# Queries and keys transposed together, the halves made from PSUM, and value products placed before the scores

### What is the reference?

```python
# q, k, v: (2, 8, 768, 64) f32; centroids: (8, 16, 64) f32
q_n = q / (norm(q) + 1e-06); k_n = k / (norm(k) + 1e-06); c_n = centroids / (norm(centroids) + 1e-06)
q_assign = argmax(einsum('bhsd,hcd->bhsc', q_n, c_n), axis=-1)
k_assign = argmax(einsum('bhsd,hcd->bhsc', k_n, c_n), axis=-1)
mask = q_assign[:, :, :, None] == k_assign[:, :, None, :]
scores = matmul(q, k.transpose(0, 1, 3, 2)) / sqrt(64)
scores = where(mask, scores, -1000000000.0)
attn = exp(scores - max(scores)); attn = attn / (sum(attn) + 1e-09)
x = matmul(attn, v)                       # 16 heads of 768 x 64
# then: x as (1536, 512), a top-1 mixture of 8 experts (512 -> 1024 -> 512),
# and a dense layer 512 -> 2048 -> 512 with a piecewise square between
```

### What does the change do?

Queries and keys of a head are loaded side by side, so that one transposition of a 128x128 piece gives q on the lower 64 partitions and k on the upper 64. ScalarE makes the high half from PSUM (with a scale that differs between the partitions), and VectorE makes the low half from PSUM. Three transfers and a copy on GpSimd spread the halves over the four places of the score products. The cluster scores use full 128-row operands with the two sets of centroids stacked. They and their labels move from slot 5 to slot 4. The one-hot transposition moves from slot 1 to slot 0, and in each slot the value products stand before the scores.

```diff
-    raw = place("raw", [P, 2, 2 * QT, D], F32, early)
-    halves = place("halves", [P, 2 * QT, 2 * D], F32R, early)
+    raw = place("raw", [P, 2, QT, 2 * D], F32, early)
+    qscale = place("qscale", [P, 1], F32, early)
...
-            def move_keys(h):
+            def spread_halves(h):
 
                 u = h % 2
+                low = qk_t[:, u, B2:B2 + QT, :].bitcast(F32)
+                high = qk_t[:, u, B1:B1 + QT, :].bitcast(F32)
+                sp.wait_ge(low_done, 2 * (h + 1))
+                sp.dma_start(qk_t[D:, u, A1:A1 + QT, :].bitcast(F32), low[0:D]).then_inc(q_low, 16)
                 sp.wait_ge(ct_done, h + 1)
-                sp.dma_start(qk_t[0:D, u, B2:B2 + QT, :].bitcast(F32), qk_t[D:, u, B1:B1 + QT, :].bitcast(F32)).then_inc(keys_low, 16)
-                sp.wait_ge(keys_low, 16 * (h + 1))
-                sp.dma_start(qk_t[D:, u, B1:B1 + QT, :].bitcast(F32), qk_t[0:D, u, B1:B1 + QT, :].bitcast(F32)).then_inc(keys_high, 16)
-
-            move_keys(0)
+                sp.wait_ge(b2_done, h + 1)
+                sp.dma_start(high[0:D], high[D:]).then_inc(k_high, 16)
+                sp.wait_ge(q_low, 16 * (h + 1))
+                sp.dma_start(low[0:D], low[D:]).then_inc(k_low, 16)
...
-                pool.tensor_copy(cst[:, u, 0, 2 * NC:3 * NC], cen_t[:, 0, c])
-                pool.tensor_copy(cst[0:D, u, 1, 2 * NC:3 * NC], cen_t[0:D, 1, c])
-                pool.tensor_copy(cst[:, u, 2, 3 * NC:4 * NC], cen_t[:, 0, c])
-                pool.tensor_copy(cst[0:D, u, 3, 3 * NC:4 * NC], cen_t[0:D, 1, c]).then_inc(cst_done, 1)
+                pool.tensor_copy(cst[:, u, :, 2 * NC:4 * NC].rearrange("p j (a c) -> p j a c", a=2), cen_t[:, :, :, c])\
+                    .then_inc(cst_done, 1)
...
-                pool.wait_ge(opa_done, 4 * h + 2)
-                pool.tensor_copy(qk_t[0:D, u, A2:A2 + QT, :], qk_t[0:D, u, A1:A1 + QT, :]).then_inc(b2_done, 1)
+                pool.wait_ge(high_done, 2 * (h + 1))
+                pool.tensor_copy(qk_t[0:D, u, A1:A1 + 2 * QT, :].rearrange("p (a t) n -> p a t n", a=2),
+                                 qk_t[0:D, u, B1:B1 + QT, :].unsqueeze(1).broadcast_to([D, 2, QT, P]))\
+                    .then_inc(b2_done, 1)
...
-            def copy_operand(h, b, u, first, bank=7):
-
-                if not first and b < 2:
-                    act.wait_ge(s_done, QT * (h - 2) + HALF * (b + 1))
-                act.wait_ge(tr_done, 4 * h + b + 1)
-                t = (A1, B1)[b // 2] + HALF * (b % 2)
+            def high_halves(h, b, u, first, bank=7):
+
+                if not first and b == 0:
+                    act.wait_ge(s_done, QT * (h - 1))
+                act.wait_ge(tr_done, 2 * h + b + 1)
+                t = B1 + HALF * b
                 act.activation(qk_t[:, u, t:t + HALF, :].rearrange("p t n -> p (t n)"), x_bank[bank], ACT.Copy,
-                               scale=QSCALE if b < 2 else 1.0).then_inc(opa_done, 1)
+                               scale=qscale[:, 0:1]).then_inc(high_done, 1)
 
             def copy_onehot(h, j, u):
 
                 act.wait_ge(oh_tr, h + 1)
+                act.wait_ge(k_low, 16 * (h + 1))
...
+            def low_halves(h, b, u, bank=7):
+
+                dve.wait_ge(high_done, 2 * h + b + 1)
+                hi, lo = (qk_t[:, u, t + HALF * b:t + HALF * (b + 1), :].rearrange("p t n -> p (t n)") for t in (B1, B2))
+                dve.scalar_tensor_tensor(out=lo, in0=x_bank[bank], scalar=qscale[:, 0:1], in1=hi.bitcast(F32),
+                                         op0=ALU.mult, op1=ALU.subtract).then_inc(low_done, 1)
...
+                    if s in (2, 3) and ahead >= 2:
+                        low_halves(h + 2, s - 2, u)
 
                     for t in range(2):
                         dve.wait_ge(pth_done, 2 * (QT * h + s) + t + 1)
                         dve.tensor_tensor(p_t[:, s % 2, 1, t], pt_ps[:, t], p_t[:, s % 2, 0, t].bitcast(F32),
                                           ALU.subtract).then_inc(ptl_done, 1)
 
-                        if s == 5 and ahead >= 2:
+                        if s == 4 and ahead >= 2:
...
-            def operands(h, b, free, tiles=range(HALF), bank=7):
-
-                if b % 2 == 0:
-                    pe.wait_ge(halves_done, 2 * h + b // 2 + 1)
+            def operands(h, b, i, u, free, bank=7):
+
+                if b == 0:
+                    pe.wait_ge(qk_in[u], 32 * (i + 1))
                 if free:
                     pe.wait_ge(*free)
-                for n in tiles:
-                    last = tr(x_bank[bank][:, n * P:(n + 1) * P], halves[:, HALF * b + n, :].bitcast(F32), ident[:])
-                if HALF - 1 in tiles:
-                    last.then_inc(tr_done, 1)
+                for n in range(HALF):
+                    last = tr(x_bank[bank][:, n * P:(n + 1) * P],
+                              raw[:, u, HALF * b + n, :], ident[:])
+                last.then_inc(tr_done, 1)
 
             def cluster_scores(h, u):
 
 
-                pe.wait_ge(opa_done, 4 * h + 4)
+                pe.wait_ge(low_done, 2 * (h + 1))
                 pe.wait_ge(cst_done, h + 1)
                 for a in range(2):
                     cols = slice(2 * NC * (1 - a), 2 * NC * (1 - a) + 4 * NC)
-                    for j, (rows, t) in enumerate(((P, A1), (D + NC, A1), (P, B1), (D + NC, B1))):
-                        tiles = qk_t[0:rows, u, t + a * HALF:t + (a + 1) * HALF, :].rearrange("p t n -> p (t n)")
-                        last = mm(ct_ps, cst[0:rows, u, j, cols], tiles, start=(a == 0 and j == 0),
-                                  stop=(a == 1 and j == 3))
+                    for j, (part, t) in enumerate(((0, B1), (1, B1), (0, B2))):
+                        tiles = qk_t[:, u, t + a * HALF:t + (a + 1) * HALF, :].rearrange("p t n -> p (t n)")
+                        last = mm(ct_ps, cst[:, u, part, cols], tiles, start=(a == 0 and j == 0),
+                                  stop=(a == 1 and j == 2))
...
+                    pe.wait_ge(q_low, 16 * (h + 1))
+                    pe.wait_ge(k_low, 16 * (h + 1))
+                    pe.wait_ge(k_high, 16 * (h + 1))
...
-            def attend(h, u, first, ahead):
+            def attend(h, i, u, first, ahead):
                 un = 1 - u
                 for s in range(QT):
                     if s in (2, 3) and ahead >= 2:
-                        operands(h + 2, BATCH_OF[s], {2: (oh_done, 2 * h + 4),
-                                                      3: (opa_done, 4 * h + 10)}[s])
-                    if s == 1 and ahead >= 1:
-                        onehots(h + 1, (opa_done, 4 * h + 9) if ahead >= 2 else None)
-                    if s == 5 and ahead >= 2:
+                        operands(h + 2, s - 2, i + 1, u, {2: (oh_done, 2 * h + 4), 3: (low_done, 2 * h + 5)}[s])
+                    if s == 4 and ahead >= 2:
                         cluster_scores(h + 2, u)
                     transpose_probs(h, s, first)
-                    if s == 5 and ahead >= 2:
+                    if s == 4 and ahead >= 2:
                         cluster_rows(h + 2)
-                    if s == 0 and ahead >= 2:
-                        operands(h + 2, 0, (cl_done, CL_PH * (h + 1) + 2))
+                    if s == 0 and ahead >= 1:
+                        onehots(h + 1)
                     if s == 1 and not first:
                         outputs_back(2 * h - 1, h - 1, un)
                     if s == 4:
-
-                        if ahead >= 2:
-                            operands(h + 2, 3, (opa_done, 4 * h + 11), (0,))
                         outputs_back(2 * h, h, u, first)
-                        if ahead >= 2:
-                            operands(h + 2, 3, None, (1, 2))
+                    if s > 0:
+                        prob_values(h, s - 1, u, first)
+                    elif not first:
+                        prob_values(h - 1, QT - 1, un, False)
                     if s < 2:
                         scores(h, 4 + s, u, first)
                     elif ahead >= 1:
                         scores(h + 1, s - 2, un, False)
...
-                    if s > 0:
-                        prob_values(h, s - 1, u, first)
-                    elif not first:
-                        prob_values(h - 1, QT - 1, un, False)
```

More of the change, by code:

```diff
@@ L67 @@
 OHW = P
-BATCH_OF = {0: 0, 2: 1, 3: 2, 4: 3}
-FIRST_BANKS = ((4, 5, 6, 7), (4, 5, 6, 4))
+FIRST_BANKS = ((4, 5), (6, 4))
 SPREAD = 2 * (BH - 2)
@@ L139, in build @@
     onehot = place("onehot", [P, HALF, OHW], F32, early)
-    cen_t = place("cen_t", [P, 2, P], F32R, early)
+    cen_t = place("cen_t", [P, 2, 2, P], F32R, early)
     back_w = place("back_w", [P, 2, BACK], F32, early)
@@ L155, in build @@
     rsum = place("rsum", [P, 2, QT], F32, small)
-    cst = place("cst", [P, 2, 4, 6 * NC], F32R, small)
+    cst = place("cst", [P, 2, 2, 6 * NC], F32R, small)
     ct_sb = place("ct_sb", [P, GW], F32, small)
@@ L210, in build @@
```

(110 more changed lines are left out.)

### Where does the old version spend its time?

The page is one execution under the profiler, slowest core; times in us unless marked ns, Lnnn a source line. Parts: engine busy times, 40 slices in busy tenths (PEclk is TensorE's granted clock), DMA queues, the critical chain, the costliest instruction groups (busy, mean ns, idle before and its releaser), DMA issues.

```text
span 903.1 us, 13721 instructions
## 1 busy us (share of the span) xinstructions
PE 818.7 (91%) x4330; PEld 681.2 (75%) x4331; DVE 493.9 (55%) x768; ACT 376.1 (42%) x761; POOL 355.2 (39%) x394
## 2 busy tenths in 40 slices
PE   4999999999999924899997997998999999999995
PEld 3788888888888713787786786786888888878884
DVE  4677777777777861344372462434445544554442
ACT  3788888888788600211212111222223322232221
POOL 6435654455532053488763863767200100010001
PEclk9999999999999965999999998999999999999998
DMA  3334433311122047879975984968000000000001
GB/s 100 92 101 143 119 93 96 116 52 44 44 61 85 26 163 226 252 243 351 342 262 170 340 273 145 339 238 272 3 1 1 35 12 1 1 36 12 1 1 46
DMA packets 48947, 111.52 MB, mean 123 GB/s; under 512 B 7056, under 2 KB 13200, under 8 KB 47888
## 3 DMA queue, kind: packets, MB, share of 16 engines
q1 hardware_dynamic: 27216, 57.78, 19.9%
q0 software_dynamic: 17408, 48.26, 16.1%
q10 hardware_dynamic: 4288, 5.03, 2.1%
HBM read 98.45 MB, written 6.32 MB: 116 GB/s over the span
## 4 chain that ended last, share of the span: by engine, by line
PE 71%; ACT 8%; DVE 7%; issue 5%; DMA 5%; POOL 2%; ACTq 1%; DVEq 0%; POOLq 0%
PE ps L1361 14%; PE ps L1348 14%; PE ps L1308 9%; PE ps L1288 8%; PE ps L1138 6%; DMA x_in<-sorted_rows 5%; DVE coef L983 4%; PE ps L1124 3%; PE ps L1093 3%; PE ps L1154 3%; PE ps L1125 2%; PE ps L1152 2%; ACT qk_t L561 2%; PE ps L1080 2%; ACT prob L572 2%
## 5 line engine op out<-in xcount | busy, mean ns | idle before, releaser
L356 POOL TENSOR_TENSOR weights<-staging,weights 128x2048 fp32r<-128x2048 f32 x34 | 156.7, 4621 | 33.2 <-DMA weights<-in_moe_w 25.6
L1361 PE MATMUL ps<-weights,g_t 128*128 128x512 f32 x576 | 143.1, 397 | 2.2 <-DVE g_t L1052 2.2
L1348 PE MATMUL ps<-y_t,weights 128*128 128x512 f32 x576 | 141.3, 395 | 0.0
L1361 PEld LDWEIGHTS ps<-weights,g_t 128*128 128x128 f32 x576 | 107.3, 188 | 28.9 <-DVE g_t L1052 3.7
L862 DVE TENSOR_TENSOR p_t<-ps,p_t 128x384 fp32r<-128x384 f32 x192 | 99.0, 551 | 53.8 <-ACT p_t L598 51.3
L1348 PEld LDWEIGHTS ps<-y_t,weights 128*128 128x128 f32 x576 | 108.2, 188 | 25.7
L1308 PE MATMUL ps<-weights,h_t 128*128 x456 | 114.6, 409 | 4.3 <-issue 4.3
L1288 PE MATMUL ps<-weights,x_t 128*128 x456 | 111.0, 400 | 2.0 <-DVE x_t L977 1.7
L534 POOL DMA_INDIRECT out<-y_sb,token_u x12 | 11.6, 970 | 247.5 <-ACT y_sb L732 245.4
L1308 PEld LDWEIGHTS ps<-weights,h_t 128*128 128x128 f32 x456 | 88.0, 196 | 25.1 <-issue 6.3
L1288 PEld LDWEIGHTS ps<-weights,x_t 128*128 128x128 f32 x456 | 85.5, 191 | 20.4 <-issue 2.6
(11 more groups left out here) (149 smaller groups left out, 1090.5 us busy)
## 6 DMA issues: line engine op xcount, KB each, us to landing
weights<-in_moe_w POOLq DMA_DIRECT2D x32, 1024.0 KB, 8.2
staging<-in_moe_w SPq DMA_DIRECT2D x32, 1024.0 KB, 5.4
qk_t<-qk_t SPq DMA_DIRECT2D x32, 192.0 KB, 2.6
x_in<-sorted_rows ACTq DMA_DIRECT2D x19, 258.0 KB, 5.0
weights<-in_moe_w_in POOLq DMA_DIRECT2D x4, 1024.0 KB, 8.1
staging<-in_moe_w_in SPq DMA_DIRECT2D x4, 1024.0 KB, 5.6
staging<-in_moe_w_out SPq DMA_DIRECT2D x4, 1024.0 KB, 6.0
weights<-in_moe_w_out POOLq DMA_DIRECT2D x4, 1024.0 KB, 7.0
```

The lines of the kernel that those rows point to most:

```text
L356: pool.tensor_tensor(weights[:, unit % 2, 1, c * CHUNK:(c + 1) * CHUNK], staging[:, n % 2, :], hi.bitcast(F32), ALU.subtract).then_inc(w_r ...
L1348: last = mm(ps[:, 4 + n % 2, :], wi[:, a, k, f * P:(f + 1) * P], y_ts[g % 2][:, b, k, :], start=(k == 0 and j == 0), stop=(k == KC - 1 and ...
L1361: last = mm(ps[:, t, :], g_t[:, n % 2, a, t * P:(t + 1) * P], wo[:, b, f, :], start=(f == 0 and j == 0), stop=(f == FC2 - 1 and j == 2))
```

### How long did it take before?

| | |
|---|---|
| median of 3 runs | 904.04 us (901.72 to 904.79) |
| profiled execution, its own time | 904.8 us |
| its span in the profile | 903.1 us |
| TensorE matmuls busy | 818.7 us, 91% of the span |
| VectorE busy | 493.9 us, 55% |
| ScalarE busy | 376.1 us, 42% |
| GpSimd busy | 355.2 us, 39% |
| share of TensorE in the chain that ended last | 71% |

### Faster or slower?

Run time went up by 2.5%.

The changed kernel takes 925.79 us (919.44 to 929.68, 10 runs) against 904.1 us for the kernel before, run beside it. The ratio is 1.0246, 95% interval 1.0214 to 1.0278: it is slower by 2.5%, where 890 us was forecast.

The account below looks back on a forecast made before the run. TensorE was taken as the attention's bound: 1.2 us saved a head less some 0.3 us of waits, net 0.9 us for 14 heads, is 12.6 us, plus about 1.5 us at the first two heads; forecast 890 us, between 882 and 901.

Parts of the forecast that it names:

- the value products ahead of the scores: Attention slots: the order moves work inside a slot and adds none; scores come about 0.7 us later, absorbed by row maxima.
- The bound: Attention stage: TensorE sets the pace, busy 39.07 of 40 us, against 29.37 for VectorE and 33.70 for ScalarE.
- The saving: TensorE, each head: 0.8 us off operand transpositions and 0.4 us off cluster scores, 1.2 us, all on the chain.
- 0.3 us a head lost to low halves and to labels in slot 4: Slot 5: VectorE's added work makes subtractions late, so TensorE waits some 0.3 us a head.
- VectorE's chain of normalisation, subtractions and labels: Slots 4 and 5: it becomes the bound, costs 1.4 us a head, time 907 us; chance of slower 0.10.
- wait for the outputs in slot 4 already: Slot 4: VectorE already waits there for the outputs' transposition, so the cluster labels are done there; no size given.
- the transfers: Loads and moves between partitions: extra transfer, GpSimd's larger copy and 256-byte pieces have most of a head's time to finish.
- The start: First two heads: they no longer wait for GpSimd's halves, which gives about 1.5 us more.

### Why was the prediction wrong?

**The main cause: the value products ahead of the scores.** A head is done in six slots. The prediction said that this order moves work inside a slot and adds none. That step failed. Two slots of a head, 1 and 4, also transpose the head's outputs on TensorE, into the PSUM bank in which the value products add up. The value products must wait until VectorE has normalised the transposed outputs out of it. In the kernel before, scores stood between. Its timeline of TensorE in slot 1, with the start of slot 2 (outputs' transposition, scores, value products, operands' transposition):

```profile
216.77 0.79 PE L1166 MATMUL ps<-back_w,o_t 128*128 128x80 f32 x6
217.35 0.42 PE L1124 MATMUL ps<-qk_t 128*128 128x384 f32 x1
...
218.24 0.44 PE L1154 MATMUL ps<-p_t,v_s 128*128 128x384 f32 x1
...
219.50 0.55 PE L1080 MATMUL ps<-ident,halves 128*128 128x128 f32 x3 [0.30 <-ACT qk_t L561]
```

The scores cover the normalisation there with 0.89 us of work. In the changed kernel nothing covers it: from the start of the outputs' transposition to the first value product go 1.45 us in slot 4 and 1.58 us in slot 1, and the transposition needs 0.58 us of them. So about 0.9 and 1.0 us are lost. With the scores put first again, and all the rest of the change kept, the kernel took 902.6 us, ratio 1.0008 to the kernel before, against 1.0246 for the change. With scores first in slots 1 and 4 alone it took 904.5 us, so it is these two waits and not scores that come late. That half of the step held: the order cost nothing in the four other slots. With only the order changed in the kernel before, it took 913.0 us, ratio 1.0124.

The Trainium skill, "PSUM — Partial Sum Buffer", section "PSUM bank collisions raise a hardware error", says that two engines at once on one bank and the same 32 partitions are an error even in disjoint columns. By that rule the wait cannot be left out, only covered or moved to another bank. No run here tested it; the trace shows only the wait, marked as 0.66 and 0.68 us of idle time in one head.

**What the order cost was larger than the waits of a head: the clock.** The period, from one head's cluster scores to the next's, rose from 18.39 to 19.62 us. Three of the heads took 21.0 us, 1.4 us more than the others, 4.2 us together. In each of those the granted clock fell to half after the waits of slot 1. Busy time of the changed kernel in stretches of 2.5 us (TensorE, its weight loads, VectorE, ScalarE, GpSimd, then the granted clock):

```profile
90.00:92.50 2.50, 1.18 (x8) 0.94 (x8) 1.27 (x4) 2.44 (x8) 0.81 (x3) 1.00 0.26 79
92.50:95.00 2.50, 2.50 (x10) 2.27 (x9) 0.50 (x2) 0.96 (x2) 2.50 (x4) 0.52 0.00 0
95.00:97.50 2.50, 2.50 (x16) 2.42 (x16) 2.17 (x4) 1.83 (x4) 1.00 (x2) 0.80 0.22 29
97.50:100.00 2.50, 2.50 (x19) 2.29 (x18) 2.35 (x5) 2.19 (x6) 1.04 (x1) 1.00 1.03 313
```

TensorE was busy 1.18 of 2.5 us, and then ran near 0.5, which is the lower of its two levels (1.2 GHz, not 2.4). At that level it did 10 matmuls in 2.5 us, and back at 1.00 it did 19. In the kernel before, in the same with only the order changed, and in the changed kernel with scores first, the clock was 1.00 from 60 to 300 us. The Trainium skill, "TensorE: Matmul & The Clock Gate", part 1, says that TensorE's clock has these two levels and goes to the lower one when the engine has been idle; the trace agrees on the levels, 0.5 and 1.0, and here the engine had been idle for part of the time only.

The 22.0 us by which the attention ended later are made up like this. The first group of cluster scores in the slots started 2.2 us sooner (24.93 against 27.18 us). From there to the last group, 14 heads on, the changed kernel took 18.5 us more (274.3 against 255.8), and 4.2 of them are the clock's. Behind that group, where the last heads run with the same order, it took 5.7 us more.

**The bound was misread.** The prediction took TensorE, busy 39.07 of 40 us, as the bound and put the whole saving on the path. That failed as well. Busy time counts matmuls that overlap. An estimate from the distances from start to start says what a head of the kernel before needs: six times 0.65 us of transposed probabilities, 0.71 of scores and 0.70 of value products; 1.3 us of operands; 1.40 of cluster scores; 0.33 each for their rows and the labels; twice 0.58 for the outputs. (Where scores follow a transposition, their first product starts some 0.1 us late and the transposition's distance is as much shorter: 0.57 and 0.79, again 1.36 together.) That is 16.9 us of a period of 18.39. So about 1.5 us a head were waits already, under a busy share of 98%. The largest, 0.6 us, is in the lines above: from the value products of slot 1 to the operands' transposition, which waits for ScalarE's label copies, go 1.26 us for 0.70 of products. The Trainium skill, "Perfetto Trace Analysis", section "Identifying the Most-Contended Engine", calls matmul busy time a poor measure of how far TensorE is from its limit; the trace agrees, 98% busy against 92% by this estimate.

**The saving was sized nearly right, and did not arrive.** By the same estimate the change takes 0.66 us of transpositions and 0.35 us of cluster scores off TensorE, 1.0 us against the 1.2 us of the prediction. With the order put back the period was 18.36 us against 18.39: none of it came through. TensorE's own work was 15.9 us by then, so its waits had grown from 1.5 to 2.5 us. Two make up most of that: 0.8 us for ScalarE's output copy in slot 1, and 0.7 us for VectorE's subtractions in slot 0.

A wait isn't its price, though. The change moved two of the label copies into slot 0, ahead of the output copy, and that is what TensorE waited 0.8 us for in slot 1. With the output copy put before them (and scores first in slots 1 and 4) that wait was gone, new ones for ScalarE stood in slots 2 and 3, and the period fell by 0.29 us to 18.07; the kernel took 900.7 us, ratio 0.9952. From slot 0 into slot 3 ScalarE then worked without a marked gap, 8.9 us on end: an exponential a slot, the copies of probabilities, the outputs and four copies of labels. With half of the label copies left out as well, 0.97 us less for ScalarE and nothing less for TensorE, those two waits went and it fell by 0.54 us more to 17.53. Work taken off TensorE brought nothing here; work taken off ScalarE brought half of itself.

**VectorE.** The prediction expected 0.3 us a head lost to low halves and to labels in slot 4, and named VectorE's chain of normalisation, subtractions and labels as the way to a slower kernel. The loss was there and larger: with the order put back, TensorE waits about 0.7 us in slot 0 and 0.15 us in slot 3 for subtractions, where the kernel before had 0.3 us in slot 3. But the labels aren't what it hangs on: with them moved to slot 5 (and the output copy first) the period changed by 0.02 us. The wait in slot 0 grew shorter by 0.2 us, and in slot 2 TensorE waited 0.15 us longer for ScalarE's label copies. The normalisation was the right instruction to name, for the wrong reason. VectorE was idle 1.61 and 1.24 us before it, so it was not overloaded there, and it is its place in TensorE's order that hurts. Nor did VectorE wait for the outputs in slot 4 already, as the prediction had it: before the change its normalisation there shows no idle time ahead of it.

**Right:** the transfers. A move between partitions still landed in 2.6 us. The loads of q and k in short pieces took 3.5 and 3.9 us in place of 2.8, with 31,888 packets under 512 bytes in place of 7,056, and no engine is seen waiting for them in the steady heads. The start was right as well: the first scores came 2.0 us sooner (19.77 against 21.77 us), where 1.5 us was expected without a row for it.

**Open:** what the 0.7 us wait for VectorE's subtractions is worth. No run took work off VectorE, and the wait for ScalarE's output copy gave back only a third of itself when it was taken away.

### What carries over to other kernels?

Before two groups of matmuls are swapped, look at which of them waits for another engine's pass over a PSUM bank, and what stands between: the group in between may be there as cover. A TensorE that is 98% busy may still wait 8% of the time, as here; add up the distances from start to start before a saving is booked at full size. When an engine with spare time over a head runs without a gap in some slots, new small work must stay out of those slots.

### What did the runs show of the hardware?

- Behind waits of 0.6 to 0.8 us, close together, the granted clock fell from 1.00 to 0.5 in three heads of the changed kernel, which took about 1.4 us longer each. Behind the same waits in its other steady heads it stayed at 1.00.
- A copy on ScalarE of 16 partitions x 384 took 0.48 us, one of 64 x 384 took 0.48 us and one of 128 x 384 took 0.49 us: the partitions made no difference that counts.
- ScalarE's copy with a scale from a tile took 0.58 us, with a constant scale 0.49 us. VectorE's product and subtraction in one instruction took 0.62 us, its plain subtraction 0.55 us, both on 128x384 from PSUM.
